# First pair's operands made in place, second pair loaded at once, constants loaded after the attention

### What does this kernel compute?

```python
def _attn_ref(q, k, v, proj):                      # q, k, v: (2, 8, 768, 64); proj: (64, 6)
    q_bits = (np.einsum('bhsd,dk->bhsk', q, proj) > 0).astype(np.int64)
    k_bits = (np.einsum('bhsd,dk->bhsk', k, proj) > 0).astype(np.int64)
    powers = 2 ** np.arange(n_bits)
    q_bucket = np.sum(q_bits * powers, axis=-1)
    k_bucket = np.sum(k_bits * powers, axis=-1)
    mask = q_bucket[:, :, :, None] == k_bucket[:, :, None, :]
    scores = np.where(mask, scale * np.matmul(q, k.transpose(0, 1, 3, 2)), -1000000000.0)
    attn = np.exp(scores - np.max(scores, axis=-1, keepdims=True))
    attn = attn / (np.sum(attn, axis=-1, keepdims=True) + 1e-09)
    return np.matmul(attn, v)
# _moe_ref:  xk, xr = mixes of x and x shifted by one token;  sigmoid(xr @ w_r) * (relu(xk @ w_k)**2 @ w_v)
# _moe2_ref: u = x + (x^T @ U @ V)^T;  u + relu(u @ w_ch1) @ w_ch2
```

### What was edited?

For pair 0 alone, operands are no longer all moved by transfers. ACT copies the high parts of head 0 into its place, DVE computes the low part of k there, and DVE writes the masks of both heads directly to their partitions, from bucket products made for each head. One transfer of 384 KB, issued by ACT, is left for head 0; the three transfers of parts stay for head 1. The loads of pair 0's k are issued by ACT beside SyncE's of q. Pair 1's q and k are loaded, once pair 0's k has landed, into a part of `xT` that is unused until later, and all four of its transposes stand between the first score tiles. The projection is split by ACT instead of DVE. V and U are loaded and split after the attention; the weights of the gated MLP for pair 0 no longer wait for them. The identity transposes go from 30 and 30 to 16, 6 and 10.

```diff
+        late_x = xT[:, 1, PAIRS // 2:PAIRS, :].rearrange("p d n -> p (d n)")
+        q_of_1, k_of_1 = (late_x[:, i * S:(i + 1) * S].rearrange("p (t n) -> p t n", t=ST) for i in range(2))
...
+        FIRST_PREP = (6, 7, 0, 1)
+        FIRST_BITS = (4, 5)
+        FIRST_MASKS = ((0, 0, 2), (0, 1, 6), (1, 0, 4), (1, 1, 6))
...
-        PREPARED = 3
+        PREPARED = 4
...                                                                    # SyncE
-            load_qk(0)
+            for h in range(2):
+                sp.dma_start(qn[:, :, h * D:(h + 1) * D],
+                             qf[h].rearrange("(t p) d -> p t d", p=P)).then_inc(q_loaded, 16)
             for h in range(2):
                 sp.dma_start(proj_in[64 * h:64 * h + 64, :], proj).then_inc(proj_loaded, 16)
+            sp.wait_ge(k_loaded, 32)
+            for h in range(2):
+                sp.dma_start(q_of_1[:, :, h * D:(h + 1) * D],
+                             qf[2 + h].rearrange("(t p) d -> p t d", p=P)).then_inc(q1_loaded, 16)
+            for h in range(2):
+                sp.dma_start(k_of_1[:, :, h * D:(h + 1) * D],
+                             kf[2 + h].rearrange("(p t) d -> p t d", p=P)).then_inc(k1_loaded, 16)
+            sp.wait_ge(prep_lo, 4)
+            move_parts(1, first_moved[1])
             load_v(0, 0)
-            copy_operands(0, first=True)
-            load_next_qk(0)
             load_v(0, 1)
+            load_b_weights(0)
             for i, m in enumerate((mu_k, mu_r)):
...
+            with sp.Fori(1, PAIRS - 1) as p:
+                step(p)
+            step(PAIRS - 1, last=True)
+            sp.wait_ge(w_split, PAIRS)
             for g in range(4):
                 sp.dma_start(raw[R * g:R * g + R, 0, 0:S], V).then_inc(const_dma, 16)
...
-            sp.wait_ge(consts_split, 1)
-            load_b_weights(0)
-            with sp.Fori(1, PAIRS - 1) as p:
-                step(p)
-            step(PAIRS - 1, last=True)
...                                                                    # GpSimd
-            pool.wait_ge(const_dma, CONST_DMAS)
-            own(high(mixv[:, 0], raw[:, 0, 0:S]))
-            own(sub(mixv[:, 1], raw[:, 0, 0:S], mixv[:, 0]))
...
             step(PAIRS - 1, last=True)
             add_parts(PAIRS - 1, 1)
+
+            pool.wait_ge(const_dma, CONST_DMAS)
...                                                                    # TensorE
+            def first_bucket_products(n):
+
+                h, side, at = FIRST_MASKS[n]
+                dst = bank_pair(at)
...
+                sums = bucket_sum if h else bucket_sum_0
+                for c0, c1 in ((0, BANK), (BANK, S)):
+                    last = mm(dst[:, c0:c1], sums[:, side], bits[:, c0:c1], True, True)
+                last.then_inc(first_bucket, 1)
...
             pe.wait_ge(ident_ready, 1)
-            keep_clock(30)
-            for i in range(3):
-                prep(0, i, RING[i])
-            pe.wait_ge(prep_lo, 1)
-            prep(0, 3, RING[0])
+            keep_clock(16, 3)
+            for i in range(4):
+                prep(0, i, FIRST_PREP[i])
+            keep_clock(6, 3)
             pe.wait_ge(proj_ready, 4)
-            bit_products(0, 0, RING[1])
-            bit_products(0, 1, RING[2])
-            for i in range(3):
-                bucket_products(0, i, RING[i])
-            keep_clock(30)
-            for n in range(SCORES_AHEAD):
-                score_tile(0, n)
-            for i in range(PREPARED):
-                pe.wait_ge(bucket_done, i + 1)
-                prep(1, i, RING[i])
+            for i in range(2):
+                bit_products(0, i, FIRST_BITS[i])
+            for n in range(3):
+                first_bucket_products(n)
+            pe.wait_ge(first_low, 2)
+            keep_clock(10, 0)
+            score_tile(0, 0)
+            first_bucket_products(3)
+            score_tile(0, 1)
+            pe.wait_ge(first_masks, 3)
+            prep(1, 0, RING[0])
+            prep(1, 1, RING[1])
+            pe.wait_ge(first_masks, 4)
+            score_tile(0, 2)
+            prep(1, 2, RING[2])
+            score_tile(0, 3)
+            pe.wait_ge(prep_lo, 5)
+            prep(1, 3, RING[0])
+            score_tile(0, 4)
...                                                                    # ACT
+            act.wait_ge(prep_lo, 4)
+            act.dma_start(qk[0][64:128, 1:4:2, :].bitcast(F32),
+                          qk_split[0:64, 1:4:2, :].bitcast(F32)).then_inc(first_moved[0], 16)
+            act.wait_ge(prep_hi, 4)
+            to(qk[0][0:64, 0:4:3, :], qk_split[0:64, 0:1, :].to_broadcast([64, 2, S])).then_inc(first_copied, 1)
+            to(qk[0][0:64, KHH, :], qk_split[0:64, 1, :]).then_inc(first_copied, 1)
             for n in range(SCORES_AHEAD - 1):
                 exp_tile(0, n)
-            for i in range(PREPARED):
-                prep_high(1, i, RING[i])
+                prep_high(1, n, RING[n % 3])
...                                                                    # DVE
+            for i in range(2):
+                cols = slice(HALF * i, HALF * (i + 1))
+                minus(qk[0][0:64, KLB, cols], bank(FIRST_PREP[2 + i], HALF)[0:64],
+                      qk_split[0:64, 1, cols]).then_inc(first_low, 1)
+            for i in range(2):
+                bit_rows(0, i, FIRST_BITS[i])
...
+            for n in range(3):
+                first_bucket_rows(n)
+            tile_min(0, 0)
+            first_bucket_rows(3)
+            tile_min(0, 1)
+            prep_low(1, 0, RING[0])
+            for n in range(2, SCORES_AHEAD):
                 tile_min(0, n)
-            for i in range(PREPARED):
-                prep_low(1, i, RING[i])
+                prep_low(1, n - 1, RING[(n - 1) % 3])
```

More of the change, by code:

```diff
@@ L66, in attention_mlp_kernel @@
     RC = DM // FT
-    CONST_DMAS = 8 * 16
+    CONST_DMAS = 6 * 16
     with ExitStack() as ctx:
@@ L143, in attention_mlp_kernel @@
         bucket_sum = gx_flat[:, S:S + 2 * P].rearrange("p (c n) -> p c n", c=2)
+        bucket_sum_0 = gx_flat[:, 0:2 * P].rearrange("p (c n) -> p c n", c=2)
         b_only = ExitStack()
@@ L165, in bank, with bank_pair @@
             return psum[:, n, 0:width]
+        def bank_pair(n):
+            return psum[:, n:n + 2, :].rearrange("p b n -> p (b n)")[:, 0:S]
         score = [psum[:, 2 * s:2 * s + 2, :].rearrange("p b n -> p (b n)")[:, 0:S] for s in range(2)]
@@ L169, in attention_mlp_kernel @@
         RING = (4, 5, 6)
+        FIRST_PREP = (6, 7, 0, 1)
+        FIRST_BITS = (4, 5)
+        FIRST_MASKS = ((0, 0, 2), (0, 1, 6), (1, 0, 4), (1, 1, 6))
         proj_loaded = sem("proj_loaded")
+        mu_loaded = sem("mu_loaded")
         const_dma = sem("const_dma")
@@ L180, in attention_mlp_kernel @@
         q_loaded = sem("q_loaded")
+        q1_loaded = sem("q1_loaded")
+        k1_loaded = sem("k1_loaded")
+        first_copied = sem("first_copied")
+        first_low = sem("first_low")
+        first_moved = [sem(f"first_moved{h}") for h in range(2)]
+        first_bucket = sem("first_bucket")
+        first_masks = sem("first_masks")
         k_loaded = sem("k_loaded")
@@ L324, in released @@
             return {"weights": (pt_lo, NS * p + i + 1), "prep": (prep_lo, 4 * (p + 1) + i + 1),
-                    "bits": (bits_done, 2 * (p + 1) + i + 1), "bucket": (bucket_done, 3 * (p + 1) + i + 1)}[kind]
+                    "bits": (bits_done, 2 * (p + 1) + i + 1), "bucket": (bucket_done, 3 * p + i + 1)}[kind]
         def bank_free(p, use, first=False, last=False, end=False):
@@ L334, in bank_free @@
             if first:
-                return prep_lo, 5 + k % len(RING)
+                return prep_lo, 4 + (4, 2, 3)[k % len(RING)]
             while not has(USES[k], False, end):
@@ L373, in load_b_weights, with move_parts, move_masks, copy_operands @@
                              w_r_t[:, :, bass.ds(p * RC, RC)]).then_inc(w_loaded, 16)
[L375 to L393, removed]
+            def move_parts(h, done):
+                rows = slice(64 * h, 64 * h + 64)
+                for dst, src in (
+                        (qk[h][0:64, 0:3, :], qk_split[rows, 0:3, :]),
+                        (qk[h][64:128, 1:4:2, :], qk_split[rows, 1:4:2, :]),
+                        (qk[h][0:64, QHL, :], qk_split[rows, 0, :])):
+                    move(dst, src).then_inc(done, 16)
+            def move_masks(h):
+                rows = slice(64 * h, 64 * h + 64)
+                for dst, src in (
+                        (qk[h][64:128, QHB, :], in_bucket[rows, :]),
+                        (qk[h][64:128, KLB, :], out_of_bucket[rows, :])):
+                    move(dst, src).then_inc(masks_moved[h], 16)
+            def copy_operands(p):
+                sp.wait_ge(prep_lo, 4 * (p + 1))
+                sp.wait_ge(s_ready, NQ * (p - 1) + 6)
+                move_parts(0, parts_moved[0])
+                sp.wait_ge(bucket_done, 3 * p)
+                move_masks(0)
+                sp.wait_ge(s_ready, NQ * p)
```

(185 more changed lines are left out.)

### What did one profiled run look like?

One profiled execution on the slowest core, in us unless ns is written; L12 is line 12 of the kernel. 1 busy time (PEld: TensorE's weight loads), 2 busy tenths in 40 slices (PEclk: granted clock), 3 DMA queues, 4 the chain that ended last, 5 costly groups with the idle time before them and its releaser, 6 DMA issues.

```text
span 743.6 us, 12514 instructions
## 1 busy us (share of the span) xinstructions
PE 713.3 (96%) x3932; PEld 638.1 (86%) x3932; DVE 392.3 (53%) x743; ACT 326.4 (44%) x688; POOL 186.3 (25%) x228
## 2 busy tenths in 40 slices
PE   7679999999999998999999999999999999999998
PEld 6578888898888987988888888898989999989987
DVE  3577989999898996365474655322311131112112
ACT  1477778797888894253342454232111111111110
POOL 2171636355452874000000054444000000000000
PEclk9899999999999999999999999999999999999999
DMA  6785685575855600000001033211200020001001
GB/s 135 168 204 141 140 204 129 142 172 135 202 125 128 158 1 1 1 0 6 1 0 62 0 105 99 86 56 58 96 33 0 1 85 0 0 0 43 1 1 42
DMA packets 60143, 55.05 MB, mean 74 GB/s; under 512 B 34000, under 2 KB 48848, under 8 KB 59088
## 3 DMA queue, kind: packets, MB, share of 16 engines
q1 hardware_dynamic: 60112, 54.65, 29.3%
HBM read 23.57 MB, written 3.15 MB: 36 GB/s over the span
## 4 chain that ended last, share of the span: by engine, by line
PE 80%; DVE 5%; SPq 4%; DMA 4%; issue 3%; ACT 2%; POOL 2%; DVEq 0%; ACTq 0%; POOLq 0%
PE psum L645 73%; PE psum L661 6%; DMA chunks<-chunks 3%; SPq L345 2%; DVE row_min L1185 1%; DVE chunks L1144 1%; ACT chunks L962 1%; PE psum L836 1%; PE psum L739 1%; DMA chunks<-gx 1%; DVE xT L1206 1%; ACT o_main L962 1%; ACT chunks L970 1%; DVE chunks L1152 1%; PE psum L709 0%
## 5 line engine op out<-in xcount | busy, mean ns | idle before, releaser
L645 PE MATMUL psum<-chunks 128*128 128x512 f32 (+2 forms) x1200 | 254.8, 360 | 8.8 <-DMA chunks<-gx 6.2
L645 PEld LDWEIGHTS psum<-chunks 128*128 128x128 f32 x1200 | 211.5, 189 | 33.8 <-DMA chunks<-gx 4.0
L1383 DVE SCALAR_TENSOR_TENSOR al<-psum,ah 128x384 fp32r<-128x384 f32 x64 | 35.7, 558 | 201.0 <-ACT ah L1122 201.0
L645 PE MATMUL psum<-uTh,chunks 128*128 128x384 f32 x512 | 141.6, 339 | 0.0
L1144 DVE TENSOR_TENSOR chunks<-psum,chunks 128x384 fp32r<-128x384 f32 x240 | 128.7, 549 | 16.6 <-ACT chunks L962 14.3
L1122 ACT ACTIVATE ah<-psum 128x384 fp32r<-128x384 f32 x64 | 31.5, 492 | 221.7 <-PE psum L645 221.7
L645 PE MATMUL psum<-chunks,ah 128*128 128x512 f32 x384 | 121.9, 399 | 0.0
L661 PE MATMUL psum<-ident,x 128*128 128x128 f32 x672 | 110.4, 279 | 7.3 <-DVE chunks L1144 3.2
L482 POOL TENSOR_TENSOR chunks<-raw,chunks 128x512 f32 (+4 forms) x48 | 68.0, 1442 | 185.5 <-ACT chunks L962 184.3
L645 PE MATMUL psum<-chunks,v_split 128*128 128x384 f32 x384 | 111.1, 371 | 2.5 <-ACT o_main L962 0.9
L962 ACT CAST chunks<-psum 128x384 fp32r<-128x384 f32 x192 | 92.0, 483 | 40.7 <-PE psum L661 24.8
(11 more groups left out here) (80 smaller groups left out, 568.9 us busy)
## 6 DMA issues: line engine op xcount, KB each, us to landing
chunks<-chunks SPq DMA_DIRECT2D x16, 576.0 KB, 5.1
raw<-in_moe_w_ch_dram SPq DMA_DIRECT2D x32, 256.0 KB, 2.8
chunks<-chunks SPq DMA_DIRECT2D x16, 384.0 KB, 6.2
x<-in_q_dram SPq DMA_DIRECT2D x16, 192.0 KB, 2.9
x<-in_k_dram SPq DMA_DIRECT2D x16, 192.0 KB, 3.7
vn<-in_v_dram SPq DMA_DIRECT2D x16, 192.0 KB, 3.6
chunks<-chunks SPq DMA_DIRECT2D x16, 192.0 KB, 6.4
chunks<-in_bucket SPq DMA_DIRECT2D x16, 192.0 KB, 5.0
```

Of the source, the lines that this page charges most:

```text
L645: return nc.tensor.matmul(dst, a, b, start=start, stop=stop)
L1383: nc.vector.scalar_tensor_tensor(out=al[:, f % 2, :], in0=bank(f % 2, HALF), scalar=0.0, in1=ah[:, f % 2, :].bitcast(F32), op0=ALU.max, op ...
```

### How fast was the old version?

| what | value |
|---|---|
| median of 3 runs | 746.64 us (746.58 to 747.65) |
| profiled execution, its own time | 745.35 us |
| its span in the trace | 743.6 us |
| TensorE matmul busy | 713.3 us (96%) |
| DVE, ACT, GpSimd busy | 392.3, 326.4, 186.3 us |
| operand move of 384 KB (`chunks<-chunks`), issue to landing, median of 16 | 6.2 us |
| load of one head's q, 192 KB, issue to landing, median of 16 | 2.9 us |

### What was expected?

Transfers were taken to bound the first 60 us, with TensorE full in the rounds. An earlier round 0 (9 us) plus a shorter mask wait (4) gave 13 us: 746.6 - 13 = 733.6, say 734 us, range 729.5 to 740.5.

### What happened to the run time?

| | before | after |
|---|---|---|
| median, 4 runs each | 746.61 us | 734.34 us (732.9 to 736.9) |
| profiled execution, its span | 743.6 us | 731.3 us |
| TensorE matmul busy | 713.3 us | 707.6 us |

What follows compares the result with a forecast made beforehand.

Steps and rivals of the forecast that it cites:

- First score 5 us earlier, by one move of 6.2 us: Prologue: head 0's one 384 KB move lands at about 14.3 us; first score starts near 14.5 instead of 19.68.
- Round 0 at 22 us, 7 us after the first score, paced by DVE: End of prologue: with pair 1 loaded early, DVE's masks, minima and low parts set round 0's start, 9 us earlier.
- The wait for pair 1's masks mostly goes: 4 us: Round 0: of 7.4 us lost to this wait and a clock of 0.86, 4 us were counted as gained.
- V and U late as the reason: Round 0: V and U hold SyncE and GpSimd at 34.38 us; without them most of the 7.4 us loss should go.
- Nothing for V and U at their new place, behind the attention: Behind the attention, GpSimd is idle and TensorE full, so no time was counted for V and U there.
- The other side: crowding, idling and a low clock, 749 us: Crowded head 0 transfer, idle TensorE, falling clock in the prologue, late split delaying gated MLP: 749 us; slower, chance 0.04.

### Why was the prediction right?

The forecast was 734 us, the measured time 734.34. The place of the gain was right, the first 60 us, and so were the two mechanisms: an earlier start of round 0 (the first of the rounds behind the prologue) and an end to the wait for pair 1's masks. That the sum came so close is in part luck, since one of its terms was twice too large and the other twice too small. Of the 9 us put down to round 0 starting at 22 instead of about 31 us, some 4 came, as it starts at 26.92. For the stretch behind it, up to 60 us in the kernel before, the forecast counted 4 us, and some 8 came: 2.5 up to the second group of pair 1's bit products, 4.0 up to pair 1's first score, and 1.6 behind it. The 2.5 us have two sources that were not separated: the kernel before made 38 matmuls there at a mean clock of 0.70 (31.09 to 38.31 us), the kernel after 31 at 1.00 (26.92 to 31.69); fewer, since transposes of pair 1 now stand in the prologue.

**First score 5 us earlier, by one move of 6.2 us.** Mis-sized: it is 2.3 us earlier (17.42 against 19.68). The move took 8.62 us, because head 1's 1152 KB were issued at the same moment on the other queue. With those held back until it had landed it took 5.16 us and the first score started at 14.09. The 6.2 us were a median over rounds, not the price in this crowd. That way of starting it earlier gained nothing, though: the kernel took 736.36 us, since ACT then waited 4.8 us for head 1's last move. The Trainium skill (DMA: Bandwidth & Descriptors, Issuing engines are not separate DMA queues) says that transfers from different issuing engines run on the same 16 DMA engines and interleave; the two durations, 8.62 and 5.16 us, agree.

**Round 0 at 22 us, 7 us after the first score, paced by DVE.** The pace was named rightly and sized too low: round 0 starts 9.5 us after the first score, at 26.92. DVE alone has one mask (1.02 us), five minima (0.96) and four low parts (0.55) there, 8.0 us. TensorE had idled for 3.69 us before the first score, and from 18 to 22 us its clock was 0.57; a group of four score matmuls took 1.49 us instead of 0.95 there. What that costs behind DVE was not separated. The first matmuls of round 0, on the other hand, ran at a clock of 1.00 (27 to 32 us), against 0.55 in the kernel before (31 to 36 us).

**The wait for pair 1's masks mostly goes: 4 us.** It goes entirely: TensorE had waited 3.79 us there (the 4.86 us that the forecast named are the last mask's time in flight), pair 1's first score gains 4.0 us, and the matmuls behind it, no longer at a clock of 0.53, another 1.6. In the kernel before TensorE was busy for 0.11 of 3.9 us and then ran 3.6 us at 0.53, mostly at the lower of its two levels, 1.2 instead of 2.4 GHz. The Trainium skill (TensorE: Matmul & The Clock Gate, Part 1) names these two rates, the lower one after idling; the stretch's 0.53 agrees.

**V and U late as the reason.** The prediction let the masks' wait go because V and U no longer hold SyncE and GpSimd. This holds for the kernel before and not for the kernel after. Moved alone in the kernel before, V and U give 5.3 us (741.42 against 746.77). With V and U put back ahead of the rounds the changed kernel took 734.32 us against 734.34, so there they cost nothing that shows. The masks were late because SyncE, held until 39.07 us, issued 1152 KB of parts right ahead of them; either moving the constants or the earlier and lighter prologue gets the parts out in time. So the parts of the change do not add up: V and U late alone give 5.3 us, pair 1 loaded early alone 2.5, and both together 9.9. The rest of the change (operands of pair 0 made in place, k loaded by ACT's queue, fewer identity transposes, the projection split by ACT) brings 736.11 to 734.34 us on top of these two; the intervals of those two ratios overlap, so about 2 us is what the medians say, and 3.3 the spans of the two profiled executions. On top of pair 1 early alone the same rest brings 9.9 us, 744.26 to 734.32.

**Nothing for V and U at their new place, behind the attention.** Right: TensorE was busy for 450.1 us of the last 453 us after, and 450.4 of 453 before.

**The other side: crowding, idling and a low clock, 749 us.** Crowding (the move's 8.62 us) and the clock's fall (0.57 from 18 to 22 us) did happen, but inside a prologue that was shorter all the same; the late split did not hold up the MLP.

The main cause of the 12.3 us is thus that pair 1's first score starts 10.6 us earlier, at 45.14 instead of 55.77: the round before it begins sooner, and its masks, no longer issued right behind 1152 KB of parts, are there in time. With the faster matmuls behind it that makes 12.2 us. No single part of the change owns this gain. Pair 1 early with V and U late reaches 9.9 us with no operand made in place; pair 1 early with the rest of the change, and V and U where they were, reaches all of it. What operands made in place give by themselves, apart from the rest that came with them, no run shows.

### What carries over to other kernels?

A transfer's price in a prologue is set by what is issued beside it: take its duration from a crowded stretch, and ask whose data must have left a buffer before the next stage may write it. Putting one transfer ahead of another only moved the wait there: with head 1's moves held back, ACT waited 4.8 us for them before it could overwrite their source. Where a late transfer ends a wait, look at what stands before it in the queue and not only at when it was issued. Two edits that remove the same wait are worth it once, as V and U late showed (5.3 us in the old kernel, nothing in the new one): undo each edit in the finished kernel, and do not only apply each to the old one.

### What did the runs show of the hardware?

Issuing a transfer takes longer right behind others: pair 1's first mask took SyncE 0.47 us to issue when the last move had been issued 7.3 us before (and also with 3.1 us between), and 2.45 us right behind 1152 KB of moves. A move of 384 KB from 64 partitions to the 64 others, 144 packets on ACT's queue, took 5.16 us beside the rest of pair 1's loads (0.41 MB), and 8.62 us with another 1152 KB issued at the same moment on SyncE's queue; from 13 to 18 us, in the latter case, the DMA engines stood at a busy share of 1.00 and moved 223 GB/s.
